# Expert layer 2 with one slot ahead of its loop over pairs, a last batch of one tile, and earlier lists in expert layer 1

**Profile.** One profiled execution on the slowest core, in us unless ns is written; L12 is line 12 of the kernel. 1 busy time (PEld: TensorE's weight loads), 2 busy tenths in 40 slices (PEclk: granted clock), 3 DMA queues, 4 the chain that ended last, 5 costly groups with the idle time before them and its releaser, 6 DMA issues.

```text
span 920.0 us, 15204 instructions
## 1 busy us (share of the span) xinstructions
PE 755.5 (82%) x5546; PEld 563.7 (61%) x5546; DVE 464.4 (50%) x1172; ACT 316.7 (34%) x586; POOL 221.6 (24%) x281
## 2 busy tenths in 40 slices
PE   0077897998893169999999999999972999999994
PEld 0066887887783135565666565566542787777783
DVE  5989999999944737474747373632111000000010
ACT  9678787886610001111112121221210222222221
POOL 0455564645250010202020201223422000000000
PEclk9998979799896559999999999999995999999997
DMA  7293866768350303131414140641119999999970
GB/s 271 44 277 92 255 149 215 174 207 233 94 126 26 138 27 138 52 137 44 146 44 146 43 147 27 226 143 42 49 43 326 327 324 330 313 326 326 324 242 10
DMA packets 94040, 151.94 MB, mean 165 GB/s; under 512 B 21845, under 2 KB 71121, under 8 KB 93216
## 3 DMA queue, kind: packets, MB, share of 16 engines
q1 hardware_dynamic: 65728, 117.48, 38.3%
q0 software_dynamic: 11520, 24.03, 9.1%
q10 hardware_dynamic: 16736, 9.68, 3.6%
HBM read 115.92 MB, written 19.53 MB: 147 GB/s over the span
## 4 chain that ended last, share of the span: by engine, by line
PE 63%; DVE 19%; issue 5%; DMA 4%; ACT 3%; SPq 2%; POOL 1%; ACTq 1%; DVEq 0%; POOLq 0%
PE bank L867 15%; PE bank L880 14%; PE bank L996 10%; PE bank L1006 9%; PE bank L820 4%; PE bank L754 3%; DMA arena<-sorted 2%; DVE arena L1055 2%; SPq L245 2%; DVE arena L1095 2%; PE bank L904 2%; DVE arena L1070 1%; DVE arena L1142 1%; PE bank L856 1%; DVE arena L1126 1%
## 5 line engine op out<-in xcount | busy, mean ns | idle before, releaser
L867 PE MATMUL bank<-arena 128*128 128x384 f32 x384 | 140.3, 506 | 4.1 <-issue 3.4
L880 PE MATMUL bank<-arena 128*128 128x384 f32 x384 | 143.0, 503 | 0.0
L754 PE MATMUL bank<-arena 96*128 96x224 f32 (+1 forms) x384 | 92.7, 406 | 23.8 <-ACT arena L529 11.1
L996 PEld LDWEIGHTS bank<-arena 128*128 128x128 f32 x864 | 100.8, 194 | 5.5 <-issue 1.0
L996 PE MATMUL bank<-arena 128*128 128x128 f32 x864 | 101.0, 278 | 0.6 <-ACT arena L707 0.6
L754 PEld LDWEIGHTS bank<-arena 96*128 96x128 f32 x384 | 81.6, 231 | 29.7 <-issue 26.3
L1006 PE MATMUL bank<-arena 128*128 128x384 f32 x288 | 98.9, 486 | 0.0
L867 PEld LDWEIGHTS bank<-arena 128*128 128x128 f32 x384 | 68.8, 192 | 41.6 <-issue 6.0
L880 PEld LDWEIGHTS bank<-arena 128*128 128x128 f32 x384 | 67.3, 190 | 32.3
L344 POOL DMA_DIRECT2D arena<-arena x132 | 73.3, 566 | 53.8 <-DVE arena L1095 45.6
L408 POOL DMA_INDIRECT arena<-rows,arena x24 | 24.7, 1031 | 234.7 <-DVE arena L1303 229.5
(11 more groups left out here) (235 smaller groups left out, 1166.2 us busy)
## 6 DMA issues: line engine op xcount, KB each, us to landing
arena<-in_moe_w SPq DMA_DIRECT2D x52, 1536.0 KB, 7.7
arena<-arena POOLq DMA_DIRECT2D x48, 144.0 KB, 3.5
arena<-arena SPq DMA_DIRECT2D x46, 144.0 KB, 3.8
arena<-in_v SPq DMA_DIRECT2D x6, 1024.0 KB, 9.9
arena<-in_a_re SPq DMA_DIRECT2D x12, 384.0 KB, 4.2
arena<-in_a_im SPq DMA_DIRECT2D x12, 384.0 KB, 4.5
arena<-in_q SPq DMA_DIRECT2D x12, 384.0 KB, 6.7
arena<-in_k SPq DMA_DIRECT2D x12, 384.0 KB, 7.6
```

What stands on the lines that cost most here:

```text
L754: mm = pe.matmul(bank[i][:, to:to + width], keys[p][0:SD, j * KW + e * P:j * KW + (e + 1) * P], queries[p][0:SD, from_:from_ + width], sta ...
L867: mm = pe.matmul(pP[f % 2][:, 0:CAP], w1_sb[p][:, kt * FF + f * P:kt * FF + (f + 1) * P], xeT[p][:, kt * CAP:(kt + 1) * CAP], start=(kt == ...
L880: mm = pe.matmul((pY, pKV)[m % 2][:, 0:DM], hT[p][:, f * CAP + t * P:f * CAP + (t + 1) * P], w2_sb[p][:, f * DM:(f + 1) * DM], start=(f == ...
L996: mm = pe.matmul(slot_hidden[f % 4][:, 0:width], w1_sb[p][:, kt * FF + f * P:kt * FF + (f + 1) * P], xeT[p][:, kt * width:(kt + 1) * width ...
```

**Timings so far.**

- median of 3 runs: 931.36 us (923.73 to 933.32)
- the profiled execution, its own time: 922.0 us
- its span in the profile: 920.0 us
- PE busy: 755.5 us (82%)
- DVE busy: 464.4 us (50%)
- ACT busy: 316.7 us (34%)
- POOL busy: 221.6 us (24%)
- mean DMA rate: 165 GB/s

**Computes.**

```python
def _moe_ref(x, w_gate, w1, w2):          # layer 1, N, D, E, F = 3072, 384, 8, 1024
    cap = N // E                          # 384 rows for each expert, no more
    for idx in np.argsort(-(x @ w_gate).flatten()):
        tok, e = idx // E, idx % E
        if assigned[tok] >= 0 or counts[e] >= cap: continue
        assigned[tok] = e; counts[e] += 1
    for e in range(E):
        mask = assigned == e
        out[mask] = np.maximum(x[mask] @ w1[e], 0.0) @ w2[e]

def _moe2_ref(x, w_skip, w_gate, w1, w2): # layer 2
    do_compute = x @ w_skip > 0           # the other rows pass unchanged
    xc = x[do_compute]
    logits = xc @ w_gate
    e_idx = np.argmax(logits, axis=1)     # any number of rows for an expert
    gate_w = softmax(logits)[row, e_idx]
    for e in range(E):
        mask = e_idx == e
        y[mask] = gate_w[mask, None] * (np.maximum(xc[mask] @ w1[e], 0.0) @ w2[e])
    out[do_compute] = xc + y
```

**Modification.** Slot 0 of layer 2 always belongs to expert 0 (at least one slot is counted for it), its weights are loaded without the table, its rows from the fixed start of the region, and its work stands ahead of the loop; the loop's pairs are slots (1, 2), (3, 4) and so on. The last batch of three tiles becomes one of two tiles and one of one. The padding of six regions moves to one queue and of two to the other. In layer 1, a phase takes up the token list of the phase before behind its top choice, not within its first digit; each gather has its own arrival, so that a transpose waits for its own; the first three transposes write three banks; and the expert work is filled in from the second digit of phase 1 on, not the fourth. Cut to its core:

```diff
-    BATCHES = [(0, NT - 2 * CT), (NT - 2 * CT, CT), (NT - CT, CT)]
+    BATCHES = [(0, NT - 2 * CT), (NT - 2 * CT, CT), (NT - CT, CT - 1), (NT - 1, 1)]
+    LOGITS_TAKEN = (E - 2, E - 1, E, E + 1)
+        first_turns = (pT[0], pY, pKV)
@@ sync
+            sp.wait_ge(ev("hidden"), FT * (E - 1))
+            up_weights("slot_up_weights", 0, w21[0:1, :, :])
+            sp.wait_ge(ev("results"), CT * (E - 1))
+            down_weights("slot_down_weights", 0, w22[0:1, :, :])
             sp.wait_ge(ev("counts_known"), 1)
-            for e in range(0, E, 2):
+            for e in range(E - 2):
                 r = sp.value_load(held_i[0:1, e:e + 1], min_val=0, max_val=E * REGION - P)
-                sp.dma_start(sorted2[bass.ds(r, P), :], padrow[:, :]).then_inc(ev("rows_padded"), 16)
+                sp.dma_start(sorted2[bass.ds(r, P), :], padrow[:, :])\
+                  .then_inc(ev("first_padded" if e == 0 else "rows_padded"), 16)
             with sp.Fori(0, n_pairs) as i:
-                for p in range(2):
-                    n = 2 * i + p
+                for p in (1, 0):
+                    n = 2 * i + 2 - p
@@ gpsimd
-                        bounds_check=N - 1, oob_is_err=False).then_inc(ev(f"rows{p}"), 16)
+                        bounds_check=N - 1, oob_is_err=False).then_inc(ev(f"rows{p}{t}"), 16)
-                if k >= 1:
-                    keep_rows(E - 3 + k)
+                if k == 1:
+                    keep_rows(E - 2)
+            keep_rows(E - 1)
+            store_slot(0, 0)
             with pool.Fori(0, n_pairs) as i:
+                for p in (1, 0):
+                    store_slot(p, 2 * i + 2 - p)
@@ scalar
-            take_logits2(E - 1)
             exp_gates(2)
+            take_logits2(NT - 1, NT)
+            exp_gates(3)
-            for e in range(1, E, 2):
+            for e in range(E - 2, E):
+            act.wait_ge(ev("first_padded"), 16)
+            act.wait_ge(ev("rows_sorted2"), 16 * NT)
+            act.wait_ge(ev("slot_taken"), 1)
+            act.dma_start(slot_xe[0], sorted2[0:P, :]).then_inc(ev("slot_rows0"), 16)
             act.wait_ge(ev("table_ready"), 1)
             act.wait_ge(ev("slots_padded"), 16)
-            act.wait_ge(ev("rows_sorted2"), 16 * NT)
-            act.wait_ge(ev("rows_padded"), 16 * E)
-            slot_rows(0, 0)
+            act.wait_ge(ev("rows_padded"), 16 * (E - 1))
+            relus2(0, 0)
+            take_turned2(1, 1)
@@ tensor
-                pe.wait_ge(ev(f"rows{n % 2}"), 16 * CT * (n // 2 + 1))
-                if m >= 1:
+                pe.wait_ge(ev(f"rows{n % 2}{t}"), 16 * (n // 2 + 1))
+                if n >= 1:
                     pe.wait_ge(ev("turned_taken"), m)
                 for kt in range(KT):
-                    mm = pe.transpose(pT[0][:, kt * P:(kt + 1) * P],
+                    mm = pe.transpose((first_turns[t] if n == 0 else pT[0])[:, kt * P:(kt + 1) * P],
-                    busy = ph >= 2 or ph == 1 and d >= 3
+                    busy = ph >= 2 or ph == 1 and d >= 1
-            ranks(2)
+            ranks(3)
+            slot(0, 0, 16, 16)
             with pe.Fori(0, n_pairs) as i:
+                for p in (1, 0):
+                    slot(p, 2 * i + 2 - p, 16 * (i + 2 - p), 16 * (i + 2))
@@ vector
-                    if ph >= 1 and rounds - ph * DIGITS == 1:
-                        place_step(ph - 1, 6)
                 best(te_(lm))
+                if ph >= 1:
+                    place_step(ph - 1, 6)
+            link(dve.tensor_scalar(nte[:, 0:1], nte[:, 0:1], 1.0, None, ALU.max))
-            link(dve.tensor_scalar(pairs, ende[:, E - 1:E], 0.5, 0.25, ALU.mult, ALU.add))
+            link(dve.tensor_scalar(pairs, ende[:, E - 1:E], 0.5, -0.25, ALU.mult, ALU.add))
             link(dve.tensor_scalar(pairs, pairs, MAGIC, MAGIC, ALU.add, ALU.subtract))
+            finish_slot(0, 0, 16)
             with dve.Fori(0, n_pairs) as i:
-                for p in range(2):
-                    dve.wait_ge(ev(f"computed_out{p}"), 16 * (i + 1))
+                finish_slot(1, 2 * i + 1, 16 * (i + 1))
+                dve.wait_ge(ev("computed_out0"), 16 * (i + 1))
+                finish_slot(0, 2 * i + 2, 16 * (i + 2))
+                dve.wait_ge(ev("computed_out1"), 16 * (i + 1))
```

More of the change, by code:

```diff
@@ L95, in build @@
         tokid = sb("tokid", [P, NT], F32)
-        within = {n: sb(f"within{n}", [P, n * E], F32) for n in (NT, NT - 2 * CT, CT)}
+        within = {n: sb(f"within{n}", [P, n * E], F32) for n in (NT, NT - 2 * CT, CT, CT - 1, 1)}
         region_starts = sb("region_starts", [P, E], F32)
         iota_e = sb("iota_e", [P, NT * E], F32)
-        slot_no = sb("slot_no", [P, NT2 + 1], F32)
+        slot_no = sb("slot_no", [P, NT2 + 2], F32)
         digits = sb("digits", [P, 4 * TH], F32)
@@ L171, in build @@
         lg2 = at(NT * E2)
-        te, earlier = marks[:, 0:(NT2 + 1) * E], marks[:, (NT2 + 1) * E:2 * (NT2 + 1) * E]
-        tef, first_row = (at(NT2 + 1) for _ in range(2))
-        tei, first_rowi = (at(NT2 + 1, I32) for _ in range(2))
+        te, earlier = marks[:, 0:(NT2 + 2) * E], marks[:, (NT2 + 2) * E:2 * (NT2 + 2) * E]
+        tef, first_row = (at(NT2 + 2) for _ in range(2))
+        tei, first_rowi = (at(NT2 + 2, I32) for _ in range(2))
         rowi, held_i, slot_at = at(2, I32), at(E, I32), at(NT, I32)
@@ L366, in _ @@
             link(pool.iota(iota_e[:, :], pattern=[[0, NT], [1, E]], base=0, channel_multiplier=0, **imprecise))
-            link(pool.iota(slot_no[:, :], pattern=[[1, NT2 + 1]], base=0, channel_multiplier=0, **imprecise))
+            link(pool.iota(slot_no[:, :], pattern=[[1, NT2 + 2]], base=0, channel_multiplier=0, **imprecise))
             for n, step in enumerate((4096, 256, 16, 1)):
@@ L419, in _, with store_slot @@
             n_pairs = pool.value_load(pairsi[0:1, 0:1], min_val=1, max_val=NT2 // 2)
-            with pool.Fori(0, n_pairs) as i:
-                for p in range(2):
[L422 to L429, removed]
+            def store_slot(p, n):
+                pool.wait_ge(ev("slot_result"), n + 1)
+                pool.sem_inc(ev("stores_begun"), 1)
+                pool.indirect_dma_start(
+                    out=out, out_offset=bass.IndirectOffsetOnAxis(ap=rowi[:, p:p + 1], axis=0),
+                    in_=res[p], in_offset=None, bounds_check=N - 1, oob_is_err=False)\
+                    .then_inc(ev(f"computed_out{p}"), 16)
+            store_slot(0, 0)
+            with pool.Fori(0, n_pairs) as i:
+                for p in (1, 0):
+                    store_slot(p, 2 * i + 2 - p)
+            pool.wait_ge(ev("computed_out0"), n_pairs * 16 + 16)
+            pool.wait_ge(ev("computed_out1"), n_pairs * 16)
+            pool.wait_ge(ev("slot_up_weights0"), n_pairs * 16 + 16)
+            pool.wait_ge(ev("slot_down_weights0"), n_pairs * 16 + 16)
         @block.scalar
@@ L614, in take_turned1 @@
                     act.wait_ge(ev("hidden"), FT * (n - 1))
+                turned = first_turns[t] if n == 0 else pT[0]
                 act.copy(xeT[n % 2].rearrange("p (k t) -> p k t", k=KT)[:, :, t * P:(t + 1) * P],
-                         pT[0][:, 0:DM].rearrange("p (k t) -> p k t", k=KT)).then_inc(ev("turned_taken"), 1)
+                         turned[:, 0:DM].rearrange("p (k t) -> p k t", k=KT)).then_inc(ev("turned_taken"), 1)
             def relu1(n, f):
@@ L637, in take_made, with take_logits2 @@
                 act.copy(xT[t], pT[0][:, 0:DM]).then_inc(ev("made_taken"), 1)
-            def take_logits2(n):
-                act.wait_ge(ev("made_logits"), CT * (n + 1))
-                cols = slice(CT * n * E2, CT * (n + 1) * E2)
+            def take_logits2(first, last):
+                act.wait_ge(ev("made_logits"), last)
+                cols = slice(first * E2, last * E2)
                 act.copy(lg2[:, cols], pC[:, cols]).then_inc(ev("logits2_taken"), 1)
@@ L658, in _ @@
                     if n >= 1 and f == 3:
-                        take_logits2(n - 1)
+                        take_logits2(CT * (n - 1), CT * n)
                 if n >= E - 2:
@@ L667, in _ @@
                         take_turned1(n + 1, t)
+            take_logits2(NT - CT, NT - 1)
             take_results(E - 1, CT - 1)
             take_made(E - 1, CT - 1)
-            take_logits2(E - 1)
             exp_gates(2)
+            take_logits2(NT - 1, NT)
+            exp_gates(3)
             def take_turned2(p, n):
@@ L947, in experts @@
                 made_turn(E - 1, CT - 1)
+                ranks(2)
                 yield
@@ L1018, in _, with slot @@
             turn_rows(0, 0, (ev("slot_rows0"), 16), 1, "turns2", "turned_taken2")
-            with pe.Fori(0, n_pairs) as i:
[L1020 to L1028, removed]
+            def slot(p, n, weights, rows_after):
+                pe.wait_ge(ev(f"slot_up_weights{p}"), weights)
+                pe.wait_ge(ev("turned_taken2"), n + 2)
+                up(p, n, P, "hidden2", "relu2")
```

(29 more changed lines are left out.)

**After the run.** Run time went down by 2.5%.

| | before | after |
|---|---|---|
| median | 927.55 us (921.41 to 933.32, 4 runs) | 902.36 us (902.15 to 902.55, 4 runs) |
| profiled execution, its own time | 922.0 us | 902.6 us |
| its span | 920.0 us | 900.6 us |
| ratio after to before | | 0.9749, 95% interval 0.9701 to 0.9797 |

A forecast was written before the change was run, and what follows sets the result against it. The prediction took TensorE as the limit in layer 1 from 345 us and in layer 2's slot loop; -10.9 + 1 - 3 - 5.5 = -18.4 us from 931.4 gave 913, stated as 912 us, 902 to 921 in eight of ten cases.

The forecast's parts named there:

- One slot fewer: End of layer 2's slot loop: the eighteenth slot is padding and falls away, 17 slots run, 10.9 us gained.
- A real store at the very end: End of the kernel: a store of real rows now closes it, and its landing may cost 1 us more.
- The earlier restart of layer 2: Ahead of the slot loop: slot 0's weights come long before, slot 1's still go out at about the same time; 3 us gained.
- The batch of one tile: Ahead of layer 2: the last tile's chain starts behind the batch before it; no size of its own.
- The earlier start of layer 1: Layer 1's expert work: first matmul near 331 us instead of 337.0; 5.5 us gained, as filling may hold up the search.
- The way to the other side: Slot loop: slot 18 holds rows, 19 slots run, search stalls on gathers, about 935 us; slower by over 1%: chance 0.03.
- The sum: Whole kernel: -10.9 + 1 - 3 - 5.5 = -18.4 us.
- The level: Starting time of the forecast: 931.4 us, giving 913, lowered to 912 because the profiled execution stood lower.

The follow-up runs named there:

- run 19: Words of "made to run 19 slots", not a run number: the changed kernel with one pair more in its loop, two slots without rows; 922.18 us, ratio 0.9956.

**Why the prediction was right.**

The prediction was 912 us, 902 to 921, and faster; measured were 902.36 us. The direction and the main term were right. The time lies only 0.36 us inside the lower edge of the range, and that it lies inside is partly luck, as the last two points show: 18.4 us were forecast from four terms, where the two profiled spans differ by 19.4 us and the medians by 25.2 us.

- **One slot fewer, forecast at 10.9 us: right, and the main cause of the faster kernel.** The prediction read the eighteenth slot as padding, because no bytes followed its store, and priced it by the distance of two stores. With two more slots that hold no row the slot loop grew from 187.5 to 209.2 us, 10.85 us a slot, and the kernel took 922.18 us; with the loop over pairs put back to start at slot 0 (18 slots), and slot 0's weights and rows late again, it took 919.81 us. An empty slot costs as much as a full one: TensorE runs the same matmuls for it, and was busy for 10.00 of the 10 us from 703 to 713 us. In the two profiled executions the loop gains 9.9 us net of waits, not 10.9. Slot 0's first 48 matmuls took 7.99 us after the change and 7.19 us before, both partly at the lower clock, which is 0.8 us of the difference; but a second execution of the changed kernel had 6.97 us there and a loop of 186.6 us, 10.8 below before's 197.4. So the 0.8 us are within what one kernel shows in two executions. The prediction had TensorE at full clock and without a break from the start of the loop; its clock was at the lower level into these 48 matmuls, and rows came late for 0.9 us before and 3.4 us after.
- **A real store at the very end, forecast to cost 1 us: wrong, nothing.** From the issue of the last store to the end of the span it takes 11.8 us after the change and 11.7 us before, where that store moved no bytes.
- **The earlier restart of layer 2, forecast at 3 us: mechanism partly right, the size less than half of what came.** From the last logits to the first slot matmul TensorE takes 16.6 us, not 22.9, a gain of 6.3 us. It has three parts. The rows are asked for 10.2 us behind the last logits instead of 15.0, 4.8 us sooner; their load is 3.3 us shorter; and ScalarE's copy of the turned rows, which waits for all the padding, gives 1.7 us back. The step that failed is the assumption that slot 1's weights would still travel with slot 0's rows. The rows are asked for at 689.3 us and the next weights at 694.8 us; the row load took 3.0 us where it had taken 6.3 us beside weight loads. How much sooner the rows would be asked for the prediction did not work out: its 3 us is one number for the whole. With slot 0's weights asked for late the restart took 22.3 us, TensorE waited 7.2 us for them and the kernel took 906.87 us. With rows and weights both late it took 24.2 us. So early rows alone bring about 1.9 us of it, and only early weights on top of them the rest; early weights with late rows were not run.
- **The batch of one tile, not priced by itself.** The prediction said that its chain starts behind the batch before it, and that is so: the single tile's ranks start on VectorE at 680.77 us, right behind the batch before it, though its logits were taken at 679.44. With a last batch of three tiles again the kernel took 898.33 us, the unchanged one beside it 897.95 us. The batch of one tile has the rows asked for sooner (10.2 us behind the last logits instead of 12.1), but that is given back to the copy that waits for the padding writes, until 695.08 us.
- **The earlier start of layer 1, forecast at 5.5 us: right in size.** The first expert matmul moved by 4.6 us, from 337.0 to 332.4 us, where the prediction had it near 331, and from the start of the search to the last logits the layer takes 392.7 us, not 398.5, which is 5.8 us. With the layer 1 part taken back that stage took 397.4 us and the kernel 908.3 us. The third transpose waits 1.6 us for its gather with the search behind it in TensorE's queue, and this did not cost more than it won. How the gain divides between the earlier lists, the gathers' own arrivals, the three banks and the earlier filling was not run.
- **The way to the other side** was that slot 18 holds rows, so that 19 slots run. The 17 stores, where before had 18, rule it out. The kernel made to run 19 slots took 922 us, where the prediction had put that case at 935 us; the 935 also held a search that stalls on its gathers, which did not come.
- **The sum.** In the two profiled executions the terms come to 9.9 for the slot, 6.3 for the restart and 5.8 for layer 1, 22.0 us. Forecast were 10.9, 3 and 5.5, less 1 for the store. The 2.5 us of row waits that the profiled execution after the change has more (3.4 against 0.9) and 0.1 us at the end bring that down to the 19.4 us between the spans. Against the later runs of the kernel before, 924.24 us (19 runs) and 922.15 us (7 runs), the gain by ratio of 2.5 to 2.6% is about 24 us, so the forecast 18.4 us were some 5 us short, 3.3 of them in the restart and 1 in the store.
- **The level.** The 18.4 us were set against a median of 931.4 us of three runs; by the later runs that base was 7 to 9 us high. A base too high and a gain too small both push the forecast up, by some 12 to 15 us together, of which the prediction took 1 back. The first four runs of the changed kernel fell at 902.15 to 902.55 us, just inside the range; four more of the same kernel took 894.93 to 900.59 us, below it.

What stays open is the spread of single executions. It shows in three places: the time at which the search begins (281.5 to 286.4 us in eight traces, with the attention unchanged), the waits for slot rows that arrive late (0.2 to 5.8 us), and the first 48 matmuls of slot 0 (6.97 to 8.49 us). The changed kernel alone had 283.4 and 286.4 us, 0.2 and 3.4 us, and 6.97 and 7.99 us, in two executions that need not have been on the same chip. So the change is not needed to explain any of them, and why they vary was not tried.

**What to carry to other kernels.**

Where a loop's count is rounded up on the chip, count what its rounding runs: the price of an empty trip is that of a full one, as long as the engine that sets the pace does the same work in it, and one trip moved ahead of a loop over pairs saves an empty trip where the count is odd (here 17). For an even count it would add one, which these inputs do not show. Before a loop that restarts an idle engine, send what is known early (here 3 MB of weights, asked for at 623.0 and 641.5 us) while the DMA engines have room (busy for 0.19 to 0.50 of the time from 615 to 655 us), and keep the small load on which the restart hangs apart from bulk loads. A wait for "all of the padding" ahead of work that needs only one part of it can hide the gain of everything placed before it.

**What the runs showed of the hardware.**

- A 194 KB load of rows took 3.0 to 4.0 us in six executions with writes of padding and kept rows in flight beside it, and 6.3 us (6.1 us in another kernel) with 1.5 MB weight loads of another queue beside it. The DMA engines were 0.99 busy in the stretch of 3.0 us and in that of 6.3 us: the share of busy time does not tell how long a small load will take.
- In after, TensorE was idle from 682.8 to 692.4 us and its granted clock was at its lower level, 1.2 GHz of 2.4 (0.50 in the window of 681 to 695 us, 0.65 from 695 to 703 us, and 1.00 behind that). The 48 matmuls of slot 0's first stage took 7.99 us, those of slot 1 5.52 us. The windows of after:

```profile
681.00:695.00 14.00, 1.12 (x5) 0.64 (x5) 7.92 (x40) 0.21 (x1) 5.90 (x6) 0.50 0.56 195
695.00:703.00 8.00, 7.35 (x44) 7.38 (x45) 0.00 (x0) 2.14 (x7) 0.00 (x0) 0.65 0.85 314
703.00:713.00 10.00, 10.00 (x62) 7.83 (x62) 0.77 (x2) 2.31 (x8) 0.98 (x1) 1.00 0.92 312
```

So this restart costs about 2.5 us of slower matmuls, though the idle time ahead of it was half of before's (from 687.4 to 706.3 us); before paid 7.19 us for the same 48, 1.7 us too much. Over the eight executions these 48 matmuls took 6.97 us (a second execution of the changed kernel) to 8.49 us (slot 0's weights asked for late); why the clock rose sooner in some was not found.
